# Forty stationary columns instead of sixty-four in the two output products

## The edit

In both output products the written rows are those of `USED` (0 to 39 and 64 to 103) instead of `HALF`, and the stationary operand is read for as many columns as there are rows written. The moving operand keeps its 64 columns, and the number of matmuls stays. `USED` is the list of the 40 real rows of each half.

```diff
-            def tiles(bk, lhs, rhs, n=C, start="each", passes_on=False, pairs=slice(0, NPP)):
+            def tiles(bk, lhs, rhs, n=C, start="each", passes_on=False, pairs=slice(0, NPP), rows=HALF):
...
-                    for rr in HALF:
+                    for rr, out_ in zip(HALF, rows):
                         fresh = start == "each" or (start == "first" and pp == pairs.start)
-                        final = nc.tensor.matmul(o[rr, pp, 0:n], lhs[rr, pp, :], rhs[rr, pp, 0:n], start=fresh,
+                        final = nc.tensor.matmul(o[out_, pp, 0:n], lhs[rr, pp, 0:out_.stop - out_.start], rhs[rr, pp, 0:n], start=fresh,
                                                  stop=not passes_on, skip_group_check=start != "each")
...
-                        tiles(P_D, s0, r[g % 2], start="first", passes_on=True)
+                        tiles(P_D, s0, r[g % 2], start="first", passes_on=True, rows=USED)
                     pe.wait_ge(e_ru, g + 1)
-                    stacked(P_D, rvu, C, start="first" if first(g) else "none").then_inc(p_y, 1)
+                    stacked(P_D, rvu, C, start="first" if first(g) else "none", out=USED).then_inc(p_y, 1)
```

## The computation

```python
for t in range(S):
    y[:, :, t] = np.einsum('bhd,bhde->bhe', rt, state)
    Sa = np.einsum('bhde,bhe->bhd', state, at)
    state_decay = state * wt[:, :, None, :] - np.einsum('bhd,bhe->bhde', Sa, bt)
    state = state_decay + np.einsum('bhd,bhe->bhde', vt, kt)
# x = y as (3072, 320)
h = np.maximum(np.maximum(x @ w1, x @ w2), x @ w3)      # 320 -> 768
x = h @ w_out                                            # 768 -> 320
h = x @ w_in                                             # 320 -> 2048
out = (h * np.tanh(softplus(h))) @ w_out2                # 2048 -> 320
```

## Where the time went without the edit

| What | Before |
|---|---|
| three runs | 1168.88 us median, 1167.13 to 1172.11 |
| profiled execution | 1166.0 us, span 1164.3 us |
| TensorE matmul busy | 1127.5 us (97%), 22004 records |
| TensorE weight load busy | 1060.5 us (91%) |
| VectorE, ScalarE, GpSimd busy | 48%, 53%, 54% |
| chain that ended last | PE 90%, DVE 4%, POOL 2% |
| L537, share of the chain | 4% |
| granted TensorE clock | 0.989 |
| L520, bf16, 64x64 with 64 moving columns | 195 to 198 ns mean of one record |

### Profiler output for the unedited kernel

One profiled execution on the slowest core, in us unless ns is written; L12 is line 12 of the kernel. 1 busy time (PEld: TensorE's weight loads), 2 busy tenths in 40 slices (PEclk: granted clock), 3 DMA queues, 4 the chain that ended last, 5 costly groups with the idle time before them and its releaser, 6 DMA issues.

```text
span 1164.3 us, 49738 instructions
## 1 busy us (share of the span) xinstructions
PE 1127.5 (97%) x22004; PEld 1060.5 (91%) x22004; DVE 553.6 (48%) x978; ACT 616.5 (53%) x1522; POOL 622.9 (54%) x703
## 2 busy tenths in 40 slices
PE   7779999999999999999999999999999999999999
PEld 6669899999999999998999999999999999999898
DVE  6676535634634544543543563464464454453120
ACT  3556655465455456455555546546536645545535
POOL 7545764465357257246456356545625725724747
PEclk7999999999999999999999999999999999999999
DMA  5435423233233142332333333323413323311312
GB/s 153 134 105 157 133 77 107 69 98 107 55 107 116 38 120 77 88 104 82 96 90 84 100 86 83 106 60 106 119 44 107 85 80 106 83 50 50 82 56 69
DMA packets 111063, 106.75 MB, mean 92 GB/s; under 512 B 51713, under 2 KB 93953, under 8 KB 110849
## 3 DMA queue, kind: packets, MB, share of 16 engines
q1 hardware_dynamic: 110848, 103.56, 31.9%
HBM read 95.65 MB, written 3.93 MB: 86 GB/s over the span
## 4 chain that ended last, share of the span: by engine, by line
PE 90%; DVE 4%; POOL 2%; DMA 1%; issue 1%; ACT 1%; SPq 0%; DVEq 0%; ACTq 0%; POOLq 0%
PE bank L654 35%; PE bank L520 20%; PE bank L702 15%; PE bank L681 6%; PE bank L537 4%; PE bank L544 3%; PE bank L560 2%; PE bank L628 2%; PE bank L550 2%; PE bank L600 2%; DVE t_b L913 2%; POOL w_in_lo L484 1%; DMA room<-wo 1%; DMA room<-wi 0%; POOL x_b L480 0%
## 5 line engine op out<-in xcount | busy, mean ns | idle before, releaser
L507 POOL TENSOR_TENSOR wl<-room,wh 128x320 fp32r<-128x320 f32 x264 | 244.7, 930 | 48.9 <-ACT wh L732 45.8
L497 POOL TENSOR_TENSOR gl<-room,gh 128x256 fp32r<-128x256 f32 x192 | 146.7, 764 | 164.1 <-ACT room L834 162.8
L913 DVE TENSOR_TENSOR t_b<-bank,level 128x512 bf16<-128x512 f32 (+1 forms) x135 | 83.7, 629 | 251.5 <-PE bank L520 251.5
L503 POOL TENSOR_TENSOR hl<-room,hh 128x256 fp32r<-128x256 f32 x72 | 61.6, 855 | 238.5 <-ACT hh L732 238.5
L732 ACT ACTIVATE wh<-room 128x320 fp32r<-128x320 f32 x264 | 124.0, 470 | 101.5 <-PE bank L702 47.3
L732 ACT ACTIVATE x_b<-bank 128x512 bf16<-128x512 f32 (+1 forms) x135 | 73.0, 548 | 157.8 <-PE bank L520 157.2
L834 ACT ACTIVATE gh<-bank 128x256 fp32r<-128x256 f32 x192 | 73.7, 384 | 109.3 <-PE bank L654 108.7
L702 PE MATMUL bank<-wh,gh 128*128 128x320 f32 x384 | 121.9, 318 | 0.0
L654 PE MATMUL bank<-x_hi,w_hi 128*128 128x256 f32 x648 | 118.0, 290 | 1.4 <-DVE x_hi L972 1.4
L702 PE MATMUL bank<-wl,gh 128*128 128x320 f32 x384 | 118.3, 308 | 0.0
L702 PE MATMUL bank<-wh,gl 128*128 128x320 f32 x384 | 118.2, 308 | 0.0
(11 more groups left out here) (124 smaller groups left out, 2599.1 us busy)
## 6 DMA issues: line engine op xcount, KB each, us to landing
room<-wo SPq DMA_DIRECT2D x264, 160.0 KB, 2.3
st<-bk SPq DMA_DIRECT2D x24, 512.0 KB, 4.6
dec<-wdec SPq DMA_DIRECT2D x24, 260.0 KB, 3.4
ak<-a_in SPq DMA_DIRECT2D x48, 128.0 KB, 4.2
r<-rv_in SPq DMA_DIRECT2D x24, 256.0 KB, 2.8
v<-rv_in SPq DMA_DIRECT2D x24, 256.0 KB, 3.1
tv<-vt_in SPq DMA_DIRECT2D x48, 80.0 KB, 2.6
vu<-vt_in SPq DMA_DIRECT2D x48, 80.0 KB, 2.6
```

The lines of the kernel that those rows point to most:

```text
L497: pool.tensor_tensor(gl[:, n % M2 % GT, :], gr[:, n % GR, :], gh[:, n % M2 % GT, :], ALU.subtract).then_inc(gl_ok, 1)
L503: pool.tensor_tensor(hl[:, m, :], h_t[:, (u * M1 + m) % HR, :], hh[:, m, :], ALU.subtract).then_inc(hl_ok, 1)
L507: pool.tensor_tensor(wl[:, n % WS, :], wr[:, n % WR, :], wh[:, n % WS, :], ALU.subtract).then_inc(wl_ok, 1)
L913: nc.vector.tensor_tensor(t_b[:, pps, :], pt(of_share(P_T, i))[:, pps, :], wide(level_mask[x])[:, pps, :], ALU.mult).then_inc(e_t, 1)
```

## Expected

TensorE was taken to bound the kernel. A saving of 0 to 2 us in the records, perhaps another microsecond from shorter first loads and nothing added went with a forecast of 1167 us, range 1155 to 1171.

## Timing with the edit

New time over old: 0.9976, so close to no change.

| What | Before | After |
|---|---|---|
| 20 runs each, interleaved | 1168.56 us (1165.58 to 1172.11) | 1165.1 us (1161.83 to 1169.36) |
| ratio | | 0.9976, 95% interval 0.9965 to 0.9986 |
| profiled execution, its span | 1166.0 us, 1164.3 us | 1165.92 us, 1164.2 us |

By the ratio, which is not the quotient of the two medians, the kernel is 0.24% faster, 1.6 to 4.1 us by the interval, so the effect is real and small.

What follows compares the result with a forecast made beforehand.

Steps and rivals of the forecast that it cites:

- The bound: TensorE, busy 97% of the span; shortening the two output products should come off the end nearly one for one.
- the 15.6 us: Both output products: saving if stationary columns alone set the pace, 46 x 0.34 us; the prediction did not believe it.
- 0 to 1.5 ns per record: Saving in each of 1472 records of the two output products, 0 to 2 us in all.
- shorter first loads: Weight loads of the two output products: perhaps another microsecond saved.
- The other side: Output products: 40-column records with 64 moving overlap less between halves, 3 ns more per record, 1173 us; chance of slower 0.04.

Runs made afterwards that it cites:

- e2_moving40_stat64: Changed kernel with both output products back at 64 stationary columns but cut to 40 moving ones; 1167.1 us, ratio 1.0002 to the kernel before.
- e4_stat8: Changed kernel with only 8 stationary columns and 8 written rows per half in both output products, 64 moving; 1166.05 us, ratio 1.0001 to the kernel before.
- e1_moving40: Changed kernel with 40 instead of 64 moving columns in both output products, 40 stationary; 1153.59 us, ratio 0.9895 to the kernel before.

## Looking back

### Why the prediction was right

**The bound.** The prediction said that TensorE bounds the kernel and a shorter product comes off nearly one for one. It holds where TensorE waits for little, from the stacked product of the fifth group to that of the last one. There the change saved 2.1 us in the two output products and the stretch lost 1.2 us, the least clean case. With 40 moving columns as well (the last 24 steps of each chunk left out) the two output products saved 12.5 us and the stretch lost 12.5 us; with 40 moving and 64 stationary columns 0.74 and 0.71 us; with one half's matmuls before the other's the products took 23.8 us more and the stretch 23.9 us. It does not hold ahead of the fifth group, where TensorE waits for the transfer of `w_out`: in the profiled executions it came there 1.3 us earlier after the change and went on 0.46 us later.

**Shorter loads uncover the streaming.** The prediction refused the 15.6 us that 24 fewer stationary columns would bring if they alone set the pace. In the runs the 64 moving columns set nearly the same pace. This is the main cause of the small result. The matmuls of a product alternate between two halves of the array (output rows 0 to 63 and 64 to 127), and with 40 stationary columns, a record follows the last one of its half every 55.9 ns when 64 columns move and every 38.5 ns when 40 move. With two halves at work that is a mean of 27.5 to 28.0 and of 18.6 to 19.4 ns per record. The kernel took 1165.1 us with the first and 1153.6 us with the second (two chips; ratios to the kernel before 0.9976 and 0.9895). Cutting only the moving columns gave nothing, ratio 1.0002, since the load of 64 stationary columns holds 58.4 ns. In these runs the distance is the larger of a loading side and a streaming side that had been nearly equal, and a cut in one side gains only the small gap between them. The table has the medians over the products at full clock, the same in both products:

| stationary columns | moving columns | run | 14 steps of one half | next record of the same half |
|---|---|---|---|---|
| 64 | 64 | before | 817 ns | 58.4 ns |
| 64 | 40 | `e2_moving40_stat64` | 817 ns | 58.4 ns |
| 40 | 64 | after | 782 ns | 55.9 ns |
| 8 | 64 | `e4_stat8` | 782 ns | 55.9 ns |
| 40 | 40 | `e1_moving40` | 539 ns | 38.5 ns |

**Two halves at once.** The order of the halves shows that two work at once: with the same matmuls, one half's first and then the other's, a record followed the last one of its half after 56 ns as before, but the mean distance went from 28 to 50 ns and the time to 1195.2 us. With 64 stationary and 64 moving columns an f32 record of the kernel before lasts 220 to 225 ns and the next one of its half follows after 58.4 ns, a bf16 record lasts 195 ns and the next follows after 32 ns; why f32 takes longer is not shown.

**The size.** The prediction gave 0 to 1.5 ns per record, 0 to 2 us in all, to the pace, and perhaps another microsecond to shorter first loads. No run shows where 0 to 1.5 ns would come from; it was the author's estimate. What the runs show in its place is that the pace gave (58.4 - 55.9) / 2 = 1.25 ns per record, 1.6 us in the 14 steps of each of 46 products, and the first step, 20 ns shorter in each, another 0.9 us. (The first step leads from the first pair of records, one in each half, to the second.) The products as a whole gave 2.6 us, inside the sum. The forecast of 1167 us lay 2 us above the 1165.1 us measured, within the spread of the runs.

**The other side.** The feared loss, that 40-column records with 64 moving columns overlap less well between the halves, did not occur: their distance fell, from 29.0 to 27.5 and from 29.8 to 28.0 ns. The loss that the runs do show is elsewhere. With 8 stationary columns the entry into the state product got 0.09 us longer, and with 40 it stayed at 0.274 us. The last step into it was 122 to 123 ns instead of 28, the same as the step from a bf16 product into the 128-row one in the kernel before. What lengthens this step is not shown.

**What stays open.** The variant with 40 moving columns fell 12.3 us (9.8 to 14.7) where its products account for 15.5 us by the starts of their records (49.2 us before, 33.7 us in the variant). From the fifth group to the last nothing is missing. Ahead of it the products saved 2.7 us in the trace and TensorE arrived only 2.2 us earlier, after a wait of 3.2 us for `w_out`. The mean granted clock of its 4 runs was 0.9855, of the 19 runs beside it 0.9883; by the slope of 5.4 us per 0.01 in the last section that is worth 1.5 us, an estimate. What is left lies within the interval. Open too is why the network's matmuls took 0.9 us more in the profile after the change.

### What to carry to other kernels

When loads and streaming of a small f32 matmul take nearly the same time (58.4 and 55.9 ns per record of one half in this kernel), cutting one operand's columns pays almost nothing: here 57 ns of a product of 1054, against 340 for both. Before padding is removed from one side, find out what pace the other side allows by itself. A product of the same kernel in which only one side is short shows the pace of the long side, and of that one alone: 64 stationary with 40 moving columns was no faster than the square one, so the loads hold the pace (58.4 ns), but whether the streaming does too took a product with 40 stationary and 64 moving columns. And keep matmuls that use different halves of the array in alternation, because that order alone was worth about 33 us here. A saving ahead of a wait for a transfer can be lost, as it was here ahead of the wait for `w_out` (there 1.3 us earlier, gone on 0.46 us later).

### What the runs showed of the hardware that was not expected

**The clock goes with most of the scatter.** In the six traces the granted clock is at 0.50 of full for different short times in the first 135 us, 3.4 to 20.5 us each, where TensorE still waits often, and at 1.00 from there on, but for 3.4 us at 1134 us in the kernel with eight stationary columns and for the last microseconds. Stretches of 30 us, with TensorE's busy time, its loads, VectorE, ScalarE, GpSimd, the granted clock, the DMA share and GB/s, for the kernel before, the changed one and the one with eight stationary columns:

```profile
30.00:60.00 30.00, 20.84 (x690) 18.51 (x686) 21.23 (x38) 15.66 (x42) 14.47 (x13) 0.94 0.46 131
60.00:90.00 30.00, 22.97 (x782) 20.46 (x784) 23.60 (x43) 17.64 (x48) 13.82 (x11) 0.97 0.44 120
90.00:120.00 30.00, 29.65 (x691) 28.16 (x686) 18.34 (x35) 17.55 (x37) 19.02 (x16) 0.97 0.52 146
120.00:150.00 30.00, 27.91 (x566) 26.02 (x568) 13.14 (x23) 18.33 (x43) 20.50 (x23) 1.00 0.42 122
```

```profile
30.00:60.00 30.00, 20.64 (x704) 18.26 (x704) 22.88 (x40) 17.07 (x46) 15.58 (x13) 1.00 0.48 134
60.00:90.00 30.00, 23.16 (x794) 20.87 (x794) 22.19 (x42) 16.94 (x46) 12.59 (x11) 0.94 0.45 126
90.00:120.00 30.00, 29.05 (x660) 27.60 (x661) 17.89 (x34) 17.38 (x37) 19.78 (x17) 1.00 0.49 135
120.00:150.00 30.00, 26.75 (x513) 25.12 (x513) 10.26 (x19) 17.88 (x43) 19.66 (x22) 0.94 0.41 120
```

```profile
30.00:60.00 30.00, 22.27 (x706) 20.10 (x704) 21.67 (x39) 15.71 (x42) 14.55 (x13) 0.86 0.45 131
60.00:90.00 30.00, 24.07 (x752) 21.64 (x748) 22.45 (x39) 17.02 (x47) 13.86 (x11) 0.88 0.43 121
90.00:120.00 30.00, 29.61 (x686) 28.09 (x684) 16.93 (x36) 17.55 (x39) 17.59 (x15) 0.95 0.49 137
```

The mean clock of the profiled executions before and after is the same (0.989 and 0.990), but it fell at other places, in the changed kernel also at 128 us, 1 us after the wait of 3.2 us for `w_out`. Over the 19 runs of the kernel before beside the experiments, the time and the mean granted clock of a run go together (correlation -0.86), with 5.4 us per 0.01 of clock; over the 20 runs of the changed kernel it is -0.78 and 5.7 us. The clocks range from 0.98 to 0.993, which accounts for most of a spread of 7 us that is larger than the effect of the change. A saving of 2 or 3 us is therefore better read as a distance between two fixed instructions at full clock than as a difference of two spans, and even there the profile after the change differs by 0.9 us from what its products give.

**A load costs by its columns.** The load of 64, 40 and 8 stationary columns takes 138, 117 and 90 ns, so 21 ns less for 24 columns and 27 ns less for the next 32.

**Small bf16 records of two halves come 16 ns apart.** A bf16 product of 16 records, 64x64 with 64 moving columns, takes 0.44 us, which is (0.44 - 0.195) / 15 = 16 ns apart on average. Within one half they are 32 ns apart.
